# The 16-bit high part of one key tile of the attention probabilities: VectorE copy in place of ScalarE exponential

## The diff under test

For the fourth key tile (kt = 3) of heads 2 to 14, 13 tiles in all, ScalarE no longer writes `p_hi`; VectorE copies `probs` to `p_hi` (fp32 to fp16, 128x768) between its seventh and eighth part of the maxima of the next head. Those who wait for the high part wait for the new semaphore. The scores of tile 5, which go into the bank that tile 3 was read from, wait for the first exponential of tile 3 only.

```diff
+    probs_high_dve = sem("probs_high_dve")
...
+    def high_by_dve(h, kt):
+        return kt == 3 and 2 <= h <= LAST_STEP
...
+    def high_known(eng, h, kt):
+        if h >= 0:
+            eng.wait_ge(probs_high_dve if high_by_dve(h, kt) else probs_high, high_count[h, kt])
...
                 for kt in tiles:
+                    if high_by_dve(h, kt):
+                        continue
                     slot = kt % RING_P
                     wait(act, pv_hi_done, T * h + kt - RING_P + 1)
                     nc.scalar.activation(p_hi[slot][:].rearrange("p (n c) -> p n c", n=2), sc[kt % 2][:, :, 0:HALF],
...
-                    pool.wait_ge(probs_high, T * h + kt + 1)
+                    high_known(pool, h, kt)
...
+            def high(h, kt):
+
+                if not (live(h) and high_by_dve(h, kt)):
+                    return
+                slot = kt % RING_P
+                wait(dve, pv_hi_done, T * h + kt - RING_P + 1)
+                dve.wait_ge(probs_full, T * h + kt + 1)
+                nc.vector.tensor_copy(p_hi[slot][:], probs[slot][:]).then_inc(probs_high_dve, 1)
...
                 out(s)
-                maximum(s + 2, 5, 6, 7, 8)
+                maximum(s + 2, 5, 6)
+                high(s + 1, 3)
+                maximum(s + 2, 7, 8)
                 chain(s + 2)
...
                     wait(pe, probs_full, T * h + kt - 1)
-                    wait(pe, probs_high, T * h + kt - 1)
+                    if kt >= 2 and high_by_dve(h, kt - 2):
+                        pass
+                    elif kt >= 2 or h > 0:
+                        high_known(pe, h if kt >= 2 else h - 1, (kt - 2) % T)
...
-                    pe.wait_ge(probs_high, T * h + kt + 1)
+                    high_known(pe, h, kt)
```

More of the change, by code:

```diff
@@ L227, in attention @@
             rest_count[h, kt] = 1 + sum(rest_by_dve(*o) == rest_by_dve(h, kt) for o in rest_count)
+    def high_by_dve(h, kt):
+        return kt == 3 and 2 <= h <= LAST_STEP
+    high_count = {}
+    for h in range(HEADS):
+        for kt in range(T):
+            high_count[h, kt] = 1 + sum(high_by_dve(*o) == high_by_dve(h, kt) for o in high_count)
+    def high_known(eng, h, kt):
+        if h >= 0:
+            eng.wait_ge(probs_high_dve if high_by_dve(h, kt) else probs_high, high_count[h, kt])
     def tile_at(n):
@@ L697, in rest @@
                         dve.wait_ge(probs_full, T * h + kt + 1)
-                        dve.wait_ge(probs_high, T * h + kt + 1)
+                        high_known(dve, h, kt)
                         nc.vector.tensor_tensor(p_lo[slot][:], probs[slot][:], p_hi[slot][:], ALU.subtract).then_inc(p_lo_dve, 1)
+            def high(h, kt):
[5 more added lines that the diff above has]
+                nc.vector.tensor_copy(p_hi[slot][:], probs[slot][:]).then_inc(probs_high_dve, 1)
             def out(h):
```

## The computation

```python
mask = q_assign[:, :, :, None] == k_assign[:, :, None, :]   # nearest of 16 centroids
scores = scale * np.matmul(q, k.transpose(0, 1, 3, 2))
scores = np.where(mask, scores, -1000000000.0)
scores = scores - np.max(scores, axis=-1, keepdims=True)
attn = np.exp(scores)
attn = attn / (np.sum(attn, axis=-1, keepdims=True) + 1e-09)
return np.matmul(attn, v).astype(np.float32)
```

## Baseline

| | before |
|---|---|
| median of 3 runs | 658.77 us (658.02 to 661.58) |
| the profiled execution's own time | 659.57 us |
| span of its profile | 657.6 us |
| PE busy | 633.1 us (96%) |
| PEld busy | 522.3 us (79%) |
| DVE busy | 435.4 us (66%) |
| ACT busy | 397.1 us (60%) |
| POOL busy | 279.6 us (43%) |

### Profiler output for the unedited kernel

The page is one execution under the profiler, slowest core; times in us unless marked ns, Lnnn a source line. Parts: engine busy times, 40 slices in busy tenths (PEclk is TensorE's granted clock), DMA queues, the critical chain, the costliest instruction groups (busy, mean ns, idle before and its releaser), DMA issues. The chain is left out here.

```text
span 657.6 us, 14714 instructions
## 1 busy us (share of the span) xinstructions
PE 633.1 (96%) x5327; PEld 522.3 (79%) x5336; DVE 435.4 (66%) x839; ACT 397.1 (60%) x555; POOL 279.6 (43%) x271
## 2 busy tenths in 40 slices
PE   8799999999999999899999999988999999999995
PEld 5478888888988886489999999646888888788884
DVE  7778888888888777765566655668348347753711
ACT  4488998999989896241345313434548448663722
POOL 4657888788887891131211121002122223312212
PEclk9899999999999999999999999998999999999998
DMA  8954554455543559658489975912753853961100
GB/s 255 211 132 120 128 131 112 104 135 130 127 97 85 157 187 384 250 159 303 167 305 362 339 277 177 386 65 68 268 191 123 300 178 146 341 260 40 34 34 33
DMA packets 59646, 119.95 MB, mean 182 GB/s; under 512 B 8388, under 2 KB 26820, under 8 KB 59585
## 3 DMA queue, kind: packets, MB, share of 16 engines
q1 hardware_dynamic: 52656, 103.09, 48.4%
q0 software_dynamic: 4672, 12.70, 6.0%
q10 hardware_dynamic: 2256, 3.34, 1.6%
HBM read 87.64 MB, written 13.63 MB: 154 GB/s over the span
## 5 line engine op out<-in xcount | busy, mean ns | idle before, releaser
L534 POOL TENSOR_TENSOR probs_lo<-probs,probs_hi 128x768 f16<-128x768 f32 x89 | 145.2, 1651 | 33.7 <-PE pv L896 27.5
L401 ACT ACTIVATE probs<-scores 128x768 f32<-128x768 f32 x96 | 77.6, 808 | 7.8 <-PE scores L861 6.9
L410 ACT ACTIVATE probs_hi<-scores 128x768 f16<-128x768 f32 x96 | 77.7, 810 | 6.9 <-PE pv L886 6.6
L671 DVE TENSOR_REDUCE max_halves<-turn 128x1 f32<-128x512 f32 x96 | 64.7, 686 | 16.3 <-PE turn L834 15.9
L1715 PEld LDWEIGHTS hT_ps_layer<-xT_layer,w 128*128 128x128 f32 x640 | 72.9, 192 | 0.9 <-DVE xT_layer L1517 0.2
L1715 PE MATMUL hT_ps_layer<-xT_layer,w 128*128 128x128 f32 x640 | 73.1, 275 | 0.0
L1309 ACT ACTIVATE w_hi<-w 128x1024 fp32r<-128x1024 f32 x64 | 62.5, 1048 | 15.4 <-issue 13.6
L1785 POOL DMA_INDIRECT out_dram<-x,y_token_layer x17 | 23.4, 1376 | 100.3 <-ACT x L1346 100.3
L1569 DVE TENSOR_TENSOR xT_lo_layer<-rank_ps_layer,xT_hi_layer 128x512 fp32r<-128x512 f32 x16 | 11.1, 692 | 73.7 <-ACT xT_hi_layer L1339 71.4
L861 PE MATMUL scores<-qA,kA 128*128 128x384 f32 x192 | 54.9, 367 | 0.6 <-ACT probs_hi L410 0.6
L1751 PE MATMUL hT_ps_layer<-w_hi,xT_hi_layer 128*128 128x512 f32 x128 | 50.0, 390 | 0.4 <-DVE xT_lo_layer L1531 0.4
(11 more groups left out here) (277 smaller groups left out, 1552.5 us busy)
## 6 DMA issues: line engine op xcount, KB each, us to landing
w<-in_moe_w_dram SPq DMA_DIRECT2D x32, 2048.0 KB, 10.6
qk_raw<-in_q_dram SPq DMA_DIRECT2D x16, 192.0 KB, 2.5
w<-in_v_dram ACTq DMA_DIRECT2D x4, 768.0 KB, 7.3
qB<-qk_hi SPq DMA_DIRECT2D x32, 96.0 KB, 2.3
kB<-qk_hi SPq DMA_DIRECT2D x32, 96.0 KB, 2.2
qA<-qk_hi SPq DMA_DIRECT2D x32, 96.0 KB, 2.5
kA<-qk_hi SPq DMA_DIRECT2D x32, 96.0 KB, 2.2
qA<-qk_lo SPq DMA_DIRECT2D x32, 96.0 KB, 2.2
```

The costliest lines, as they stand in the source:

```text
L401: nc.scalar.activation(probs[slot][:].rearrange("p (n c) -> p n c", n=2), sc[kt % 2][:, :, 0:HALF], ACT.Exp, scale=SCALE).then_inc(probs_f ...
L410: nc.scalar.activation(p_hi[slot][:].rearrange("p (n c) -> p n c", n=2), sc[kt % 2][:, :, 0:HALF], ACT.Exp, scale=SCALE).then_inc(probs_hi ...
L534: nc.gpsimd.tensor_tensor(p_lo[slot][:], probs[slot][:], p_hi[slot][:], ALU.subtract).then_inc(p_lo_pool, 1)
L671: ins = nc.vector.tensor_reduce(mh[:, t + part // 2, 0:1], turn[b][:, 0:WIDE], AX.X, ALU.max)
```

## On the chip

The kernel now needs 1.2% more time.

| | before | after |
|---|---|---|
| median | 658.8 us (658.02 to 661.58, 4 runs) | 666.76 us (665.57 to 670.31, 4 runs) |
| profiled execution's own time | 659.57 us | 666.47 us |
| span of its profile | 657.6 us | 664.7 us |

The ratio after to before is 1.0122 (95% interval 1.0074 to 1.017): the kernel became slower by 1.2%, 8.0 us.

What follows compares the result with a forecast made beforehand. TensorE was taken to set the pace in steady attention, briefly stopped by engines close behind. Its 0.27 us gain against VectorE's delay, partly taken back, netted +0.1 us a step, 13 x 0.1 = 1.3 us: 660.0 us, range 655.5 to 665.0.

Steps and rivals of the forecast that it cites:

- The length of the copy: VectorE's copy in attention: 768 columns estimated at 0.55 us, from 420 ns for 512 fp32 columns with some 0.15 us fixed.
- The way to the slower side: Copy contends with GpSimd and takes 0.95 us, 0.4 us more on the same path: about 665 us; slower chance 0.30.
- The 0.27 us stop before the last tile's scores: TensorE's last-tile scores start 0.27 us late behind ScalarE's second exponential; removing that could win 13 x 0.27 = 3.5 us.
- way to the faster side: VectorE's waits absorb its delay in most steps, the 0.27 us stays won: about 655.5 us; faster chance 0.18.
- ScalarE's freed 0.81 us: ScalarE loses one 0.81 us exponential 13 times; most freed time becomes waiting, since its next works follow TensorE's transposes.
- The sum, +0.1 us a step, +1.3 us in all: TensorE arrives 0.27 us earlier, is released about 0.25 us later, part taken back: 13 x 0.1 = 1.3 us, 660.0 us.
- GpSimd's earlier low parts: After VectorE's delay, TensorE waits less for GpSimd's low parts, whose start moves forward, taking back part of about 0.25 us.

## Review

### Why the prediction was wrong

The prediction was 660.0 us (655.5 to 665.0), within 0.5% of before; the kernel took 666.76 us, 1.2% slower than before.

**Main cause.** The 13 copies put on VectorE took 1.04 us each in the median, in place of the 0.55 us that the sum had taken, because each met a running GpSimd operation and ended 0.41 to 0.43 us after it. They stand on a path that TensorE waits for: the last maxima, the chain of small operations on them, the first low part of q and k. This path grew from 4.28 to 4.89 us, and the step (one head) from 13.98 to 14.55 us; 13 steps give 7.4 us of the 8.0 us. With the copy alone added to the kernel before, ScalarE keeping its exponential, the kernel took 666.19 us. With the change whole and GpSimd's next operation held back until the copy is done, 12 of the 13 copies took 0.55 or 0.56 us and the kernel 660.27 us.

- **The length of the copy: the step that failed.** The prediction took "an estimated 0.55 us" for 768 columns, from a 420 ns copy of 512. As the length of a copy with nothing beside it this was right (0.56 us). In its place the copy took 1.04 us. The 420 ns row comes from the expert stage, where GpSimd is idle most of the time, and the term was used in attention, where GpSimd worked without a gap from 131.08 to 142.97 us. The trace of before had what was needed. These are GpSimd's operations in it around 141.53 us, when the copy was due to start:

```profile
141.11 1.01 POOL L547 TENSOR_TENSOR x<-o_attn,o_mean 128x384 f32<-128x384 f32 x1
142.07 0.90 POOL L541 TENSOR_TENSOR v_lo<-w,v_hi_and_one 128x384 f16<-128x384 f32 x1
```

  A copy that must stand until 142.12 and then needs 0.42 us is 1.0 us long. The Trainium skill, "SBUF — State Buffer", section "Who interferes with whom", states the rule: VectorE in a two-port mode and GpSimd share one pair of ports, and the one that issues first keeps it for the whole instruction while the other is fully blocked. The trace agrees, both ways: copies of 0.89, 1.04, 1.16 and 1.43 us all ended 0.42 us after the GpSimd operation that had begun before them, and GpSimd's next small subtraction, issued beside the copy, took 1.20 us in place of 0.89 us. Which mode the copy ran in, no run here shows.
- **The way to the slower side.** It was named: a copy of 0.95 us by contention with GpSimd, about 665 us. The mechanism was right and its length 0.09 us short, but no row was given for the length, it was taken as the exception where it is what happens in every step, and the range ended at its time.
- **The 0.27 us stop before the last tile's scores.** The prediction said that it would go, and that TensorE would be stopped again by the low part. Both happened: with the exponential and its wait taken out and no copy put in, the stop before the scores was gone, and 0.31 us appeared at the small transposes of the maxima. That kernel took 658.83 us against 659.2 us, no difference. So the prediction's way to the faster side, 3.5 us won (655.5 us), was not there to be had: the small transposes already started 0.61 us after the low part in before, and 0.60 us after it in that kernel, so VectorE's path, and not the stop, set their time.
- **ScalarE's freed 0.81 us.** That it would only turn into waiting was right: over 60 to 245 us ScalarE's wait for the transposes of q and k went from 2.8 to 12.0 us, and without any copy it was still 8.7 us.
- **The sum, +0.1 us a step, +1.3 us in all.** It holds for a copy of the assumed length: with the 0.56 us copy a step took 14.06 us in place of 13.98 us, and the kernel was 1.1 us above before (0.0 to 0.37%). The grounds were less exact. The prediction made VectorE about 0.3 us late and took part of it back by GpSimd's earlier low parts. Measured, VectorE was only 0.12 us late at the low part (4.40 against 4.28 us). The maximum after the copy started 0.22 us later than before, counted from the first pair (1.78 against 1.56 us), and the next one followed at 0.60 us, where before it had followed at 0.69 us. GpSimd's part was not tested alone, and there was little to take back: from 60 to 245 us TensorE's weight loads waited 1.0 us for its low parts in before and 0.7 us with the 0.56 us copy.

### What to carry to other kernels

Before an SBUF-to-SBUF copy is moved to VectorE, read what GpSimd runs at the moment where the copy will land: if an operation is under way, count its remainder and then nearly the whole copy (here 0.42 of 0.56 us). A wait of GpSimd for the copy, where GpSimd has idle time anyway, may win it back; here it won 6.5 of 8.0 us. And before a stop of the engine that sets the pace is counted as a gain, look for its next wait: if what it waits for there hangs on work that was issued ahead of the stop, the time only moves to that wait.

### What the runs showed of the hardware

- The block appears inside the busy time of the VectorE instruction, not as a wait: 0.56 us alone, 0.89 to 1.43 us beside GpSimd, by the remainder of GpSimd's operation. Halving the columns took only 0.2 us off 1.04 us.
- GpSimd is held up in its turn, and by less when the copy is shorter: its 128x384 subtraction beside the copy took 0.89 us before, 1.20 us beside the copy of 768 columns and 1.00 us beside that of 384.
- The fp32 to fp16 copy of 768 columns took 0.56 us, and the fp32 to fp32 copy of 512 columns 0.42 us: 0.73 against 0.82 ns a column, so narrowing the type made it no slower.
